# First routing: VectorE applies the block weights itself, the bias is computed earlier, and GpSimd's drain is left out

**Profiler page.** One profiled execution on the slowest core, in us unless ns is written; L12 is line 12 of the kernel. 1 busy time (PEld: TensorE's weight loads), 2 busy tenths in 40 slices (PEclk: granted clock), 3 DMA queues, 4 the chain that ended last, 5 costly groups with the idle time before them and its releaser, 6 DMA issues.

```text
span 1913.3 us, 36333 instructions
## 1 busy us (share of the span) xinstructions
PE 1813.0 (95%) x9866; PEld 1439.7 (75%) x9866; DVE 1478.4 (77%) x3286; ACT 1172.8 (61%) x2459; POOL 949.3 (50%) x903
## 2 busy tenths in 40 slices
PE   8999999999989749999999999996999999999996
PEld 5777767676758638888888788785788888888885
DVE  4867999999997867776777677775677777777775
ACT  1786454545534437777777777774566666666664
POOL 1446555555542357777777777774333333333333
PEclk9999999999989869999999999997999999999998
DMA  2003455556857421111111111225211121121211
GB/s 92 1 2 95 104 122 126 119 127 139 194 110 155 77 69 41 48 47 46 47 48 47 47 46 47 48 62 97 69 44 44 44 64 45 50 85 44 97 50 52
DMA packets 233676, 138.31 MB, mean 72 GB/s; under 512 B 142329, under 2 KB 221379, under 8 KB 233459
## 3 DMA queue, kind: packets, MB, share of 16 engines
q1 hardware_dynamic: 211634, 97.46, 22.2%
q0 software_dynamic: 21952, 39.76, 7.7%
HBM read 96.19 MB, written 43.09 MB: 73 GB/s over the span
## 4 chain that ended last, share of the span: by engine, by line
PE 56%; issue 2%; POOL 1%; DMA 1%; DVE 1%; ACT 0%; POOLq 0%; DVEq 0%; SPq 0%; ACTq 0%
PE moe_po L1517 9%; PE moe_po L1521 8%; PE moe_ph L1517 8%; PE moe_ph L1521 8%; PE moe_ph L1518 8%; PE moe_po L1518 8%; PE moe_pback L1672 2%; PE moe_pback L2147 1%; PE moe_px L2125 1%; PE moe_px L1649 1%; POOL rows L1948 1%; DMA moe_w_raw<-in_moe_w 1%; DMA moe_x<-attention,moe_at 0%; DMA out<-moe_o,moe_idx 0%; POOL out L2358 0%
## 5 line engine op out<-in xcount | busy, mean ns | idle before, releaser
L2358 POOL DMA_INDIRECT out<-moe_o,moe_idx x196 | 192.0, 980 | 381.7 <-DVE moe_o L2286 327.2
L2276 DVE SCALAR_TENSOR_TENSOR moe_h_lo<-moe_ph,moe_h_hi 128x512 fp32r<-128x512 f32 x384 | 259.8, 688 | 118.7 <-ACT moe_h_hi L2210 111.6
L1517 PE MATMUL moe_ph<-moe_x_hi,moe_w_hi 128*128 128x512 f32 x760 | 308.2, 406 | 4.6 <-issue 1.4
L1517 PE MATMUL moe_po<-moe_h_hi,moe_w_hi 128*128 128x512 f32 x760 | 305.3, 402 | 0.3 <-ACT moe_h_hi L1743 0.3
L1521 PE MATMUL moe_po<-moe_h_lo,moe_w_hi 128*128 128x512 f32 x760 | 298.1, 392 | 3.1 <-DVE moe_h_lo L2276 1.9
L1521 PE MATMUL moe_ph<-moe_x_lo,moe_w_hi 128*128 128x512 f32 x760 | 299.1, 394 | 0.0
L1518 PE MATMUL moe_ph<-moe_x_hi,moe_w_lo 128*128 128x512 f32 x760 | 298.1, 392 | 0.0
L2210 ACT ACTIVATE moe_h_hi<-moe_ph 128x512 fp32r<-128x512 f32 x384 | 229.5, 598 | 111.3 <-PE moe_ph L1521 103.0
L1518 PE MATMUL moe_po<-moe_h_hi,moe_w_lo 128*128 128x512 f32 x760 | 296.3, 390 | 0.0
L1847 DVE SCALAR_TENSOR_TENSOR moe_h_lo<-moe_ph,moe_h_hi 128x512 fp32r<-128x512 f32 x376 | 257.3, 689 | 35.8 <-ACT moe_h_hi L1743 29.7
L1743 ACT ACTIVATE moe_h_hi<-moe_ph 128x512 fp32r<-128x512 f32 x376 | 225.1, 604 | 82.6 <-PE moe_ph L1521 67.6
(11 more groups left out here) (248 smaller groups left out, 3324.1 us busy)
## 6 DMA issues: line engine op xcount, KB each, us to landing
moe_x<-rows SPq DMA_DIRECT2D x49, 260.0 KB, 2.9
X<-in_x SPq DMA_DIRECT2D x64, 192.5 KB, 5.2
V<-in_v SPq DMA_DIRECT2D x64, 192.5 KB, 4.4
XF<-in_xf SPq DMA_DIRECT2D x64, 192.5 KB, 2.6
moe_w_raw<-in_moe_w SPq DMA_DIRECT2D x24, 512.0 KB, 4.3
SPEC<-attention SPq DMA_DIRECT2D x23, 512.0 KB, 7.3
attention<-POOLED SPq DMA_DIRECT2D x48, 220.0 KB
rows<-moe_out,moe_r_idx POOLq DMA_INDIRECT x196
```

The source lines that it names most:

```text
L1517: nc.tensor.matmul(o, hi, m_hi, start=start, stop=False)
L2276: nc.vector.scalar_tensor_tensor(out=h_lo[c][:], in0=ph[c % 4][:], scalar=0.0, in1=h_hi[c][:].bitcast(F32), op0=ALU.max, op1=ALU.subtract) ...
L2358: pool.indirect_dma_start(dst, bass.IndirectOffsetOnAxis(ap=idx[:, a:a + 1].bitcast(U32), axis=0), o[:, a, :], None, bounds_check=last_row ...
```

**Timings so far.**

| what | before |
|---|---|
| median of 3 runs (lowest, highest) | 1911.49 us (1910.75, 1913.51) |
| the profiled execution: its own time | 1915.14 us |
| its span in the trace | 1913.3 us |
| TensorE busy, granted clock over the span | 95%, 0.971 |
| VectorE busy | 77% |
| ScalarE, GpSimd busy | 61%, 50% |

**Task.**

```python
h_filt = (np.maximum(pos_emb @ w1, 0.0) @ w2) * window
y = np.fft.irfft(np.fft.rfft(x * v, n=L) * np.fft.rfft(h_filt, n=L)[None], n=L)[:, :S]
x = (x * y).reshape(B * S, D)                       # the transform: a long convolution
logits = x @ w_gate + modality_bias[modality_id]    # the first routing
e_idx = np.argmax(logits, axis=1)
gate_w = softmax(logits)[e_idx]
out[mask] = gate_w[mask, None] * (np.maximum(x[mask] @ w1[e], 0.0) @ w2[e])   # per expert e of 8
```

**Change tried.**

1. **Compare.** VectorE does the multiplication by the block's number itself, as a third instruction of each `compare`; GpSimd's 23 multiplications go. TensorE no longer waits for the `lo` comparison by itself.
2. **Offset by a half.** All places are kept 63.5 lower (63.5 is subtracted once, in group 0). Rounding to `hi` is then one instruction fewer, `lo` runs from -63.5 to 63.5, and the tables `count` and `penalty` are changed to fit. The penalty is added in the same instruction that scales. A new tile `count_hi` holds whole numbers for `hi`.
3. **Order in `places`.** The three operations of `gates` stand between dependent operations of `places`; `above` and `owner` of the five groups are computed once, after the last compare; the copy of the found positions stands before `match_slots`.
4. **Bias.** GpSimd waits for unit 51 instead of unit 63 (`bias_end` is 20) before the bias, and for unit 58 (`meta_end` is 27) before the memset.
5. **Ends.** Both blocks are made without GpSimd's drain. The final tile is multiplied in four parts, each scattered when it is ready, and GpSimd's wait for the first experts' DMAs stands before them.

```diff
-        "ids": f32(ids), "valid": f32(valid), "penalty": f32(BIG * (1.0 - valid)),
+        "ids": f32(ids), "valid": f32(valid), "penalty": f32(ROUND + BIG // 128 * (1.0 - valid)),
...
-        "count": f32(np.tile(np.repeat(np.arange(128), LANES), (128, 1))), ...
+        "count": f32(np.tile(np.repeat(np.arange(128) - 63.5, LANES), (128, 1))), ...
...
+    def reach(self, n):
+        self.eng.wait_ge(self.sem, self.base + n)
...
             ch.step(nc.vector.tensor_tensor_scan(run[j][:].rearrange(flat), ...
             ch.settle()
-            ch.step(nc.vector.tensor_scalar(whole[:], run[j][:, :, n - 1], 1.0 / 128, -63.5 / 128, ALU.mult, ALU.add))
+            ch.step(nc.vector.tensor_scalar(whole[:], run[j][:, :, n - 1], 1.0 / 128, ROUND, ALU.mult, ALU.add))
...
-            ch.step(nc.vector.tensor_scalar(whole[:], whole[:], ROUND, None, ALU.add))
-            ch.settle()
             ch.step(nc.vector.tensor_scalar(ends[:], whole[:], -ROUND, None, ALU.add))
-            ch.settle()
+            at = ch.n
+            dve.wait_ge(exp_done, j + 1)
+            ch.step(nc.vector.reduce_sum(se[:, 0:n], ez[j % 2][:, 0:n, :], AX.X))
+            ch.reach(at)
             ch.step(nc.vector.scalar_tensor_tensor(out=width[:], ...
+            at = ch.n
+            ch.reach(at - 1)
+            ch.step(nc.vector.tensor_scalar(se[:, 0:n], se[:, 0:n], 1e-9, None, ALU.add))
+            ch.reach(at)
+            ch.step(nc.vector.tensor_tensor_scan(upper[:, j, :], ...
+            at = ch.n
+            ch.reach(at - 1)
+            nc.vector.reciprocal(meta[:, b:b + n, 1], se[:, 0:n]).then_inc(gate_done, 1)
+            ch.reach(at)
+            ch.step(nc.vector.tensor_tensor(out=lower[:, j, :], ...
...
-            ch.step(nc.vector.tensor_tensor(out=pos[:, b:b + n], in0=pos[:, b:b + n], in1=penalty[:, b:b + n],
-                                            op=ALU.add))
-            ch.settle()
-            ch.step(nc.vector.tensor_scalar(hi_f[:, b:b + n], pos[:, b:b + n], 1.0 / 128, -63.5 / 128,
-                                            ALU.mult, ALU.add))
-            ch.settle()
-            ch.step(nc.vector.tensor_scalar(hi_f[:, b:b + n], hi_f[:, b:b + n], ROUND, None, ALU.add))
+            ch.step(nc.vector.scalar_tensor_tensor(out=hi_f[:, b:b + n], in0=pos[:, b:b + n], scalar=1.0 / 128,
+                                                   in1=penalty[:, b:b + n], op0=ALU.mult, op1=ALU.add))
...
-            nc.vector.tensor_tensor(out=at_hi[q][:], in0=counts(NW), in1=lanes(hi, m, NW), op=ALU.is_equal
+            nc.vector.tensor_tensor(out=at_hi[q][:], in0=counts(count_hi, NW), in1=lanes(hi, m, NW), op=ALU.is_equal
                                     ).then_inc(hi_done, 1)
-            nc.vector.tensor_tensor(out=at_lo[q][:], in0=counts(128), in1=lanes(lo, m, 128), op=ALU.is_equal
-                                    ).then_inc(lo_done, 1)
+            nc.vector.tensor_tensor(out=at_lo[q][:], in0=counts(count, 128), in1=lanes(lo, m, 128), op=ALU.is_equal)
+            dve.wait_ge(hi_done, m + 1)
+            nc.vector.tensor_tensor(out=both[q][:, :, 0:NW, :], in0=at_hi[q][:], in1=lanes(first, m, NW), op=ALU.mult
+                                    ).then_inc(first_done, 1)
...
-        pool.wait_ge(fft.prod_done, 2 * fft.NT)
+        pool.wait_ge(fft.prod_done, 2 * (fft.NU + bias_end))
...
+        pool.wait_ge(fft.prod_done, 2 * (fft.NU + meta_end))
         nc.gpsimd.memset(meta[:], 0.0).then_inc(cleared, 1)
-        for m in range(NM):
...
-            nc.gpsimd.tensor_tensor(out=both[q][:, :, 0:NW, :], in0=at_hi[q][:],
...
-        rows(total(dve, plan))
+        g = total(dve, plan)
+        dve.wait_ge(back_done, g + 1)
+        dve.wait_ge(sent, g * (16 * TA))
+        nc.vector.tensor_copy(idx[:], meta_b[:, :, 0])
+        for a in range(TA):
+            nc.vector.tensor_scalar(o[:, a, :], pgroups[:, a // 2, a % 2, :], meta_b[:, a, 1:2], None, ALU.mult
+                                    ).then_inc(ended, 1)
...
-        body(g, None, None, None)
         first.landed()
+        for a in range(TA):
+            pool.wait_ge(ended, a + 1)
+            send_piece(a)
...
-            block = early.enter_context(nc.Block())
+            block = early.enter_context(nc.Block(no_gpsimd_drain=True))
...
-        block = ctx.enter_context(nc.Block())
+        block = ctx.enter_context(nc.Block(no_gpsimd_drain=True))
```

More of the change, by code:

```diff
@@ L1000, in first_routing @@
     x, x_in, wg = tables.x, tables.x_in, tables.wg
+    mod = sb("mod", [128, NB])
+    nmod = sb("nmod", [128, NB])
+    bias = sb("bias", [128, NB, NE])
+    bias1 = sb("bias1", [128, NB, NE])
+    bias_end = -(-space.at // (2 * F4))
+    meta = sb("meta", [128, NB, PITCH - D])
+    meta_end = -(-space.at // (2 * F4))
     xT = [sb(f"xT{n}", [128, 512]) for n in range(PB)]
@@ L1035, in first_routing @@
     width = sb("width", [128, NE])
-    upper = sb("upper", [128, NE])
-    lower = sb("lower", [128, NE])
-    above = sb("above", [128, NE])
+    upper = sb("upper", [128, NG, NE])
+    lower = sb("lower", [128, NG, NE])
+    above = sb("above", [128, NG, NE])
     opened = [sb(f"opened{n}", [128, NE]) for n in range(2)]
@@ L1042, in first_routing @@
     shift = sb("shift", [128, NG])
-    column = sb("column", [128, TA * TMAX], BF16)
+    column = late.take([128, TA * TMAX], BF16)
     at_lo = [ring.take([128, MG // LANES, 128, LANES], BF16) for n in range(RING)]
@@ L1381, in lanes, with counts @@
                 [128, MG // LANES, n, LANES])
-        def counts(n):
-            return count[:, 0:n, :].unsqueeze(1).to_broadcast([128, MG // LANES, n, LANES])
+        def counts(x, n):
+            return x[:].unsqueeze(1).to_broadcast([128, MG // LANES, n, LANES])
         def compare(m):
@@ L1405, in _ @@
                 compare(m)
-            gates(j)
             places(j)
@@ L1434, in _ @@
         take_slots(nc, ch, k)
+        dve.wait_ge(found, 1)
+        nc.vector.tensor_copy(k.where[:, 0:TA * TMAX], pwhere).then_inc(found, 1)
         match_slots(nc, ch, k)
@@ L1439, in _ @@
         write_plan(nc, ch, k, k.plans[0], False, planned)
-        dve.wait_ge(found, 1)
-        nc.vector.tensor_copy(k.where[:, 0:TA * TMAX], pwhere).then_inc(found, 1)
         dve.wait_ge(found, 2)
```

76 lines of the change are left out of this document (32 added, 44 removed).

**Forecast.** VectorE was taken to set the pace in the transform's last units and its finish to move the end one for one; 5.5 - 2.6 - 6.0 - 0.5 - 1.0 = -4.6, median 1911.49 to 1906.9 us, range 1900.5 to 1914.5.

**Effect.** Faster: a run takes 0.88% less time than it did.

The changed kernel is **faster**, by more than was forecast: 1895.3 us (median of 4 runs, 1894.89 to 1897.46) beside 1912.5 (4 runs of the kernel before on the same chip, 1910.75 to 1914.22). The ratio is 0.9912, 95% interval 0.9895 to 0.993, so the gain is 17.2 us, between 13 and 20. The forecast was 4.6 less, and its range ended at 1900.5.

What follows compares the result with a forecast made beforehand.

Steps and rivals of the forecast that it cites:

- E: Program's end: leaving out GpSimd's drain saves between 0 and 7 us, taken as -1.0.
- The third rival: Program's end: the drain is most of the 7 us, -5 there, 1902.9 us in all; chance 0.15.
- A: Transform's end: moving the bias earlier delays VectorE by turns with GpSimd, net +5.5 us, bounds +1.1 and +10.1.
- the credit for the old tail: Transform's end: without the bias there, an undisturbed end would come 3.45 us earlier.
- B: First matches of groups 1 and 2: TensorE waits less for the first product, -2.6 us, between -1 and -5.
- C: VectorE's last routing stretch from 645.87: shorter compares, gates and places, and the rest, -6.0 us.
- D: Last tile: the first quarter is done after 0.2 us instead of 0.69, -0.5 us.
- The rival that the clock stays at 1.2 GHz: Transform's last units: starved TensorE doesn't recover, bias costs +10.1, matches gain nothing, 1915.1 us, slower; chance 0.12.
- The one that VectorE's queued instructions go first: Bias after the last fold: VectorE doesn't take turns, bias costs +1.1, 1902.5 us; chance 0.10.
- the one of a product at one element per cycle: Compares: VectorE's product takes 0.26 us more 11 times, 0.3 in each first match, 1910.3 us; chance 0.10.

Runs made afterwards that it cites:

- Experiment 2: Changed kernel with GpSimd's drain late in the first block, after no, one early, 20 or 40 extra gathers: 1896.43, 1895.59, 1902.79, 1901.05 us; one late gather also tried.
- Experiment 4: Changed kernel with bias at its old place: 1894.17 us; kernel before with the bias's move alone: 1913.93; changed kernel with bias operations held for units 60, 61, 62: 1887.91.
- experiment 5: Changed kernel with GpSimd multiplying each hi comparison by the block's number again, TensorE waiting for lo by itself: 1900.71 us, ratio 0.9926 to the kernel before.

**Why the prediction was wrong.**

The sign was right and the size was not. Its steps, the largest miss first:

- **E failed, by 5.9 us: -1.0 forecast, -6.9 measured.** The prediction had ends of 0 and 7 and took the value of the nearest row, VectorE's 0.59 at the first block's barrier. But that row shows the drain of a GpSimd that had issued no DMA, and the one at the end follows 588. Experiment 2 shows that what GpSimd has issued decides. The row was near in form and far in what matters; the 7 us without any record behind the last landing were themselves the better evidence. The third rival, given 0.15, said that the drain is most of the 7 us (-5), and it is the case that came true. The Trainium skill's figure ("Runtime: NRT & Kernel Launch", The ~15µs preamble/postamble breakdown), about 5 us behind a kernel, can't be taken off the 7 here. The trace disagrees with the 2.2 that this would leave for the drain and the barrier: 6.9 went, and only 1.4 are left between the last scatter's record and the end of the span.
- **A was half right: +5.5 forecast, +2.9 at the end of the transform, and 0 to 4 in the time.** Place, turns and durations came out (operations at 541.90, 545.15 and 548.20; 3.14, 3.14, 3.70; unit 63 9.2 later, forecast 9). The step that failed is the credit for the old tail, 3.45: the undisturbed end was worked out with TensorE's durations at 1.2 GHz (L444 3.24), although the same text has the clock back before unit 63. In the tail it measured 2.25 and 1.73, and from unit 63's L567 to the last L576 are 12.7 us instead of 15.6. Those 2.9, less the 0.3 by which unit 63 itself came later than forecast, are the 2.6 of error at that point. Experiment 4 gives the credit directly: with nothing in VectorE's way the end comes 6.0 us before the old one, not 3.45. What the text says of the time up to 606 came out: at TensorE's wait for the row load the delay was still 1.8 to 2.9 us (67.8 beside 66.0 behind the L591 with the bias late, 68.3 beside 65.5 in the kernel before). What it left out is behind 606, where the wait for group 1 goes.
- **B came out at -1.9 in its two waits of group 0 and group 2** (1.65, at 596.21 in the trace of before, to 0.80; 3.43 to 2.36), and the wait of group 1 was the wrong one to count: it also goes where GpSimd still forms the product (experiments 4 and 5), when TensorE comes late from the row loads. From the L591 named above to group 3's logits A and B together were +2.9 forecast and -3.1 measured (105.15 to 102.08). But the clock was 0.92 in the one trace and 0.96 in the other. At a like clock the kernel before and the kernels of the changed form are 105.2 beside 103.5 and 103.9 (0.92 and 0.91), and 102.2 beside 102.1 and 102.7 (0.96): between -1.7 and +0.5. Whether the change itself makes these falls of the clock rarer stays open.
- **C is right to the hundredth, -6.0 and -5.99, partly by luck.** The product at 0.34 is right, and experiment 5 gives 2.65 for it, where the prediction's terms make 2.9. (By the rule of the Trainium skill, "VectorE: DVE Perf Modes", What auto-detection actually checks, the trace agrees.) The last group gained 1.94 as forecast (6.32 to 4.38), but only 0.59 of it is the interleaving; the rest is the rounding steps and `above` and `owner`, which left that path, and the 0.46 of waiting for GpSimd that went with the product. The prediction laid too much on the order.
- **D: -0.5 forecast, -1.2 measured.** The quarters were priced about right (0.34); the 0.87 between the multiplication and GpSimd's issue, most likely its earlier waits, were not priced at all.
- **Sum**: E -6.9, C -6.0, D -1.2 and -3.1 for A and B make -17.2, which is the difference of the medians. That it fits to the tenth is luck: the -3.1 holds a difference of clock, and the medians' difference is known to 3 or 4 us. E, C and D, which are read from stretches that repeat within 0.1 us from trace to trace, make -14.1 of it.

The rival that the clock stays at 1.2 GHz fell: 0.50 at 550 to 560, 0.99 from 560 to 570. The one that VectorE's queued instructions go first fell too (3.14 for L602 at once), and so did the one of a product at one element per cycle.

**What to carry to other kernels.**

Time at the end of a program that no record explains is a candidate in itself. Bound it by what it can be there, and don't take its price from an event of the same name elsewhere until what it depends on is the same. Here GpSimd had issued 588 indirect DMAs and waits for the last of them anyway, so that its drain could be left out, for 6.9 us.

Work that takes turns with another engine isn't made cheap by moving it to an earlier place, only by laying it beside instructions that it doesn't disturb: the same three operations in a row behind the last fold cost 7 to 9 us more than between units, where they made no VectorE instruction longer. Placed late, at the transform's end, they cost some 6 us more.

**What the runs showed of the hardware that was not expected.**

- GpSimd's drain at a block's end: 0 after no or one indirect DMA, also one that has just landed; 1.6 us after 20, of which the last landed 60 us before; 2.9 after 40; 6.9 after 588.
- A GpSimd operation of 1472 elements with two SBUF inputs takes 2.73 (the sum of the two products 3.31) beside VectorE instructions that read PSUM and slows none of them. Beside VectorE's with two SBUF inputs each of those takes 3.1 us instead of 0.6.
- The bf16 multiplication of 512 elements follows the compare pattern: 0.42 long, the next instruction 0.34 after its start.
- Kernels that are alike in the routing differ by up to 3 us between the end of the transform and group 3's logits, and the granted clock there goes with it: 1.00 with 100.7 us, 0.96 with 102.1 and 102.7, 0.91 with 103.5 and 103.9. TensorE's wait for a row load there was between 0.25 and 3.02 where GpSimd issued no gathers of its own, 5.18 with twenty.
